# Maxima tiles one unit sooner, an eleventh expert buffer, and six second-half maxima of the first pair in its prologue

## What was changed

The maxima of the next pair begin at unit 2 of a step instead of unit 3, and the row of a first half is transposed one unit sooner (in step 0 it stays at unit 9). In the prologue (s = -1) six tiles of the second half of pair 0 are added at units 9 and 10; the cluster products, their copies and the argmax of pair 1 move back behind them, with its one-hot transposes at unit 2 of step 0; pair 0's second row is formed at unit 2 of step 0 instead of 4; the preparation of pair 2 shifts by two units. SyncE sends a second-half row ahead of the raw weight loads. ScalarE's first four weight splits move from units 8..11 to 4..7. At the end the ring has eleven buffers: `wex` lies in what was the attention output's place and is loaded once the slot sums are formed, and other buffers are laid out anew. The transposes of the combination weights move behind expert units 5, 6 and 7, and the first `pick` product goes ahead of the last expert unit.

```diff
-    W_FIRST = (8, 9, 10, 11)
+    W_FIRST = (4, 5, 6, 7)
-    NRING = NEARLY + NCK + NWEB + 1
+    NRING = NEARLY + NCK + NWEB + 2
...
-        hrel = sb("hrel", [P, NG, F2])
-        hT = sb("hT", [P, NG, KF2, P])
...
+        wex = sb("wex", [P, KD * F2])
+        hrel0 = sb("hrel0", [P, F2])
+        hT0 = sb("hT0", [P, KF2, P])
...
         def clbank(r, h):
-            return zbank if r == 0 and h == 1 else misc
+            return zbank if r <= 1 and h == 1 else misc
+        def prep_place(s, u):
+            return u - 2 if s == 0 else u
-        OFF = 3
+        OFF = 2
         def max_tiles(s, u):
             if s == -1:
-                return [(0, 3 * (u - 4) + j) for j in range(3)] if 4 <= u < 8 else []
-            if s == 0 and u < 4:
-                return [(0, NHM + 3 * u + j) for j in range(3)]
-            if s == 0 and u < 6:
-                return [(1, 3 * (u - 4) + j) for j in range(3)]
+                k0 = 3 * (u - 4) if u < 8 else 3 * (u - 5)
+                return [(0, k0 + j) for j in range(3)] if 4 <= u < 8 or u in (9, 10) else []
+            if s == 0 and u < 2:
+                return [(0, NHM + 6 + 3 * u + j) for j in range(3)]
+            if s == 0 and u < 11:
+                return [(1, 3 * (u - 5) + j) for j in range(3)] if u >= 5 else []
...
         def max_row(s, u):
-            if s == 0 and u == 4:
+            if s == 0 and u == 2:
                 return 0, 1
-            if 0 <= s < NP - 1 and u == 9:
+            if 0 <= s < NP - 1 and u == (9 if s == 0 else OFF + 6):
                 return s + 1, 0
...
         def sync_moe(sp):
             sp.wait_ge(lg_ready, 1)
+            load_ew(sp, NRING - 2)
+            sp.wait_ge(si_ready, 1)
             load_ew(sp, NRING - 1)
             for L in range(NRING, len(EW)):
                 sp.wait_ge(ew_used, L - NRING + 1)
                 load_ew(sp, L)
...
-            for L in range(9, LAST + 1):
+            for L in range(9, LAST):
                 layer2(L)
-            for g in range(NG):
-                pe.wait_ge(so_set, g + 1)
-                last = pe.matmul(bank[7][0:96, :], pick[:, g, :, :], so[:, g, :], start=(g == 0), stop=(g == NG - 1))
+            pick_slots(0)
+            layer2(LAST)
+            last = pick_slots(1)
...
                         for e in range(WS * s, WS * (s + 1)):
                             keep_split(sp, e)
-                        if WS * (s + 1) < NHALF:
-                            for e in range(WS * (s + 1), WS * (s + 2)):
-                                load_raw(sp, e)
+                    if s >= 1:
+                        send_m(sp, s, 1)
+                    if s >= 0 and WS * (s + 1) < NHALF:
+                        for e in range(WS * (s + 1), WS * (s + 2)):
+                            load_raw(sp, e)
...
-                    if s >= 1:
-                        send_m(sp, s, 1)
...
-                        if s == -1 and u == 9:
+                        if s == -1 and u == 8:
                             act.wait_ge(filled, NFILL)
                             send_m(act, 0, 0)
-                        if s == 0 and u == 5:
+                        if s == 0 and u == 3:
                             send_m(act, 0, 1)
```

More of the change, by code:

```diff
@@ L104, in clustered_attention_rational_ffn_soft_moe @@
         xs.close()
-        hrel = sb("hrel", [P, NG, F2])
-        hT = sb("hT", [P, NG, KF2, P])
-        cT = sb("cT", [3 * SLOTS, NTILE, P], F32R)
-        beside = sb("beside", [P, KD * B * S - NG * F2 - NG * KF2 * P - NTILE * P])
+        wex = sb("wex", [P, KD * F2])
+        hrel0 = sb("hrel0", [P, F2])
+        hT0 = sb("hT0", [P, KF2, P])
+        assert KD * F2 + F2 + KF2 * P == KD * B * S
         phi_sb = sb("phi_sb", [P, KD, SLOTS])
@@ L150, in clustered_attention_rational_ffn_soft_moe @@
         web = sb("web", [P, NWEB, KD * F2])
-        wec = sb("wec", [P, NCK, KD * F2])
+        wec = [sb("wec0", [P, KD * F2])]
+        mid = ExitStack()
+        wec.append(sb("wec1", [P, KD * F2], F32, mid))
+        mid.close()
+        hrel1 = sb("hrel1", [P, F2])
+        hT1 = sb("hT1", [P, KF2, P])
+        cT = sb("cT", [3 * SLOTS, NTILE, P], F32R)
+        beside = sb("beside", [P, KD * F2 - F2 - KF2 * P - NTILE * P])
+        wec.append(sb("wec2", [P, KD * F2]))
+        assert NCK == 3
+        hrel, hT = (hrel0, hrel1), (hT0, hT1)
         assert KD * F2 == 2 * KD * TOK
@@ L183, in clustered_attention_rational_ffn_soft_moe @@
         s3 = sb("s3", [3 * SLOTS, DM], F32R)
-        so = hrel[:, 0, :].rearrange("p (g n) -> p g n", n=DM)
+        so = wec[2][:, 0:NG * DM].rearrange("p (g n) -> p g n", n=DM)
         cex = lgT[:, :].rearrange("p (t c s) -> p t c s", c=NCH, s=SLOTS)
@@ L203, in clbank @@
         def clbank(r, h):
-            return zbank if r == 0 and h == 1 else misc
+            return zbank if r <= 1 and h == 1 else misc
         def ohbank(r, h):
-            return obank if r == 0 and h == 1 else misc
+            return obank if r == 0 and h == 1 else zbank if r == 1 and h == 1 else misc
+        def prep_place(s, u):
+            return u - 2 if s == 0 else u
         mxrow = mbank[1][0:T, HALF:HALF + P]
-        OFF = 3
+        OFF = 2
         def max_tiles(s, u):
             if s == -1:
-                return [(0, 3 * (u - 4) + j) for j in range(3)] if 4 <= u < 8 else []
-            if s == 0 and u < 4:
-                return [(0, NHM + 3 * u + j) for j in range(3)]
-            if s == 0 and u < 6:
-                return [(1, 3 * (u - 4) + j) for j in range(3)]
+                k0 = 3 * (u - 4) if u < 8 else 3 * (u - 5)
[4 more added lines that the diff above has]
+                return [(1, 3 * (u - 5) + j) for j in range(3)] if u >= 5 else []
             if 0 <= s < NP - 1 and u >= OFF:
@@ L315, in ew_buf @@
             if b_ < NEARLY + NCK:
-                return wec[:, b_ - NEARLY, :]
+                return wec[b_ - NEARLY][:, :]
             if b_ < NEARLY + NCK + NWEB:
                 return web[:, b_ - NEARLY - NCK, :]
-            return wet[:, :]
+            return wet[:, :] if b_ == NEARLY + NCK + NWEB else wex[:, :]
         def load_ew(sp, L, part=range(4)):
@@ L447, in combination_transposed @@
                 for c in range(NCH):
-                    last = pe.transpose(bank[5 + i_ % 2][0:96, c * P:(c + 1) * P], c3[:, i_, c, :].bitcast(F32), ident[:, :])
+                    last = pe.transpose(bank[6 - i_ % 2][0:96, c * P:(c + 1) * P], c3[:, i_, c, :].bitcast(F32), ident[:, :])
                 last.then_inc(cT_ready, 1)
@@ L468, in turn @@
                         last = pe.transpose(bank[3 + half][:, f * P:(f + 1) * P],
-                                            hrel[:, g, (4 * half + f) * P:(4 * half + f + 1) * P], ident[:, :])
+                                            hrel[g][:, (4 * half + f) * P:(4 * half + f + 1) * P], ident[:, :])
                     last.then_inc(hT_ready, 1)
@@ L475, in layer2 @@
                     pe.wait_ge(hT_set, 2 * (g + 1))
+                    pe.wait_ge(cT_set, 2 + g)
                 if L < LAST:
@@ L482, in layer2, with pick_slots @@
                         pe.wait_ge(last_in[j], 16)
-                    last = pe.matmul(bank[5 + g][32 * j:32 * j + 32, :], hT[:, g, 2 * c4 + f, 32 * j:32 * j + 32],
+                    last = pe.matmul(bank[5 + g][32 * j:32 * j + 32, :], hT[g][:, 2 * c4 + f, 32 * j:32 * j + 32],
                                      w[:, j, f, :], start=(c4 == 0 and f == 0), stop=(c4 == 3 and f == 1))
                 last.then_inc(ew_used, 1)
[L487 to L493, removed]
+            def pick_slots(g):
+                pe.wait_ge(so_set, g + 1)
+                return pe.matmul(bank[7][0:96, :], pick[:, g, :, :], so[:, g, :], start=(g == 0), stop=(g == NG - 1))
+            for L in range(5):
+                layer1(L)
             turn(0)
             layer1(5)
+            combination_transposed(0)
+            layer1(6)
+            combination_transposed(1)
+            layer1(7)
             combination_transposed(2)
-            layer1(6)
-            layer1(7)
-            pe.wait_ge(cT_set, TH)
             layer2(8)
             turn(1)
-            for L in range(9, LAST + 1):
+            for L in range(9, LAST):
                 layer2(L)
-            for g in range(NG):
-                pe.wait_ge(so_set, g + 1)
-                last = pe.matmul(bank[7][0:96, :], pick[:, g, :, :], so[:, g, :], start=(g == 0), stop=(g == NG - 1))
+            pick_slots(0)
+            layer2(LAST)
+            last = pick_slots(1)
             last.then_inc(sf_ready, 1)
@@ L532, in relu @@
                 for n1 in range(N1):
-                    act.activation(hrel[:, g, n1 * DM:(n1 + 1) * DM], H1[g][n1][:, :], ACT.Relu).then_inc(h1_set, 1)
+                    act.activation(hrel[g][:, n1 * DM:(n1 + 1) * DM], H1[g][n1][:, :], ACT.Relu).then_inc(h1_set, 1)
             def combination_out(i_):
@@ L537, in combination_out @@
```

(65 more changed lines are left out.)

## What the kernel has to compute

```python
# 1 clustered attention: 2 batches x 8 heads, 768 positions, width 64, 16 clusters per head
q_assign = argmax(q_n @ c_n.T); k_assign = argmax(k_n @ c_n.T)      # normalised q, k, centroids
scores = where(q_assign == k_assign, (q @ k.T) / 8, -1e9)
scores = scores - scores.max(-1); attn = exp(scores); attn /= attn.sum(-1) + 1e-9
x = attn @ v                                        # -> 1536 tokens x 512
# 2 rational FFN: 512 -> 2048 -> 512
h = x @ w_in
g = (a0 + a1*h + a2*h**2 + a3*h**3) / (1 + |b0|*|h| + |b1|*h**2 + 1e-6)
x = g @ w_out
# 3 soft mixture of experts: 8 experts, 4 slots each, inner width 1024
logits = x @ phi
slot_input = softmax(logits, tokens).T @ x
slot_out[e] = relu(slot_input[e] @ w1[e]) @ w2[e]
out = softmax(logits, slots) @ slot_out
```

## Where the time went without the edit

| | us or share |
|---|---|
| median of 3 runs | 645.97 (645.65 to 651.95) |
| profiled execution: own time, span | 650.24, 648.4 |
| TensorE matmul busy | 584.7 (90%) |
| TensorE weight load busy | 391.9 (60%) |
| VectorE busy | 460.3 (71%) |
| ScalarE busy | 354.4 (55%) |
| GpSimd busy | 190.8 (29%) |
| mean granted TensorE clock | 0.975 |

### Profiler output for the unedited kernel

The page is one execution under the profiler, slowest core; times in us unless marked ns, Lnnn a source line. Parts: engine busy times, 40 slices in busy tenths (PEclk is TensorE's granted clock), DMA queues, the critical chain, the costliest instruction groups (busy, mean ns, idle before and its releaser), DMA issues.

```text
span 648.4 us, 8492 instructions
## 1 busy us (share of the span) xinstructions
PE 584.7 (90%) x2893; PEld 391.9 (60%) x2893; DVE 460.3 (71%) x788; ACT 354.4 (55%) x644; POOL 190.8 (29%) x140
## 2 busy tenths in 40 slices
PE   3668899989898989899999999999999999978974
PEld 1345555546464645544788887888888888853311
DVE  4556567656766656576899999999999999953103
ACT  5225466646666655575766666666666666631202
POOL 8535486848585849550000000000000000000000
PEclk9999799979999989899999999999999999998988
DMA  7788677876868483236277777675556755595985
GB/s 158 204 187 276 172 229 197 250 177 192 234 200 228 158 220 132 77 131 259 97 288 289 285 289 289 241 256 195 191 191 224 293 194 194 191 326 200 386 315 194
DMA packets 74986, 142.79 MB, mean 220 GB/s; under 512 B 31840, under 2 KB 42176, under 8 KB 68800
## 3 DMA queue, kind: packets, MB, share of 16 engines
q1 hardware_dynamic: 71640, 141.43, 66.6%
q10 hardware_dynamic: 3304, 0.83, 0.7%
HBM read 101.81 MB, written 19.92 MB: 188 GB/s over the span
## 4 chain that ended last, share of the span: by engine, by line
PE 53%; DVE 16%; POOL 9%; issue 7%; DMA 5%; SPq 4%; ACT 4%; DVEq 0%; POOLq 0%; ACTq 0%
PE bank L789 13%; PE bank L776 13%; PE bank L1057 7%; PE bank L1071 6%; POOL psm L923 5%; PE bank L1034 4%; DMA ops<-mrow 3%; POOL ops L947 3%; PE bank L457 2%; DVE hd L732 2%; DVE gh L729 2%; DVE hd L735 2%; DVE gl L738 2%; DVE hw L712 2%; DMA wec<-in_moe_w_dram 2%
## 5 line engine op out<-in xcount | busy, mean ns | idle before, releaser
L1306 DVE TENSOR_REDUCE pmax<-bank 128x1 f32<-128x384 f32 x192 | 103.5, 553 | 71.3 <-PE bank L1034 71.0
L776 PE MATMUL bank<-xhl,wr 128*128 128x512 f32 x576 | 138.5, 390 | 0.0
L1153 ACT ACTIVATE pr<-bank 128x384 f32<-128x384 f32 x192 | 91.2, 495 | 70.1 <-PE bank L1057 67.1
L1057 PE MATMUL bank<-ops 128*128 128x384 f32 x384 | 111.3, 376 | 16.4 <-DMA ops<-mrow 16.4
L776 PEld LDWEIGHTS bank<-xhl,wr 128*128 128x128 f32 x576 | 107.9, 188 | 23.7 <-DMA wr<-w_kept_dram 0.7
L789 PE MATMUL bank<-wr,gh 128*128 128x512 f32 x384 | 118.4, 389 | 0.0
L923 POOL TENSOR_TENSOR psm<-pr,psm 128x768 f32<-128x768 f32 x56 | 102.3, 1826 | 23.6 <-ACT pr L1153 21.9
L1057 PEld LDWEIGHTS bank<-ops 128*128 128x128 f32 x384 | 67.1, 198 | 48.9 <-DMA ops<-mrow 21.9
L1071 PE MATMUL bank<-pr,vn 128*64 128x384 f32 x384 | 86.4, 530 | 0.0
L789 PEld LDWEIGHTS bank<-wr,gh 128*128 128x128 f32 x384 | 72.1, 188 | 14.9
L789 PE MATMUL bank<-wr,gl 128*128 128x512 f32 x192 | 75.2, 391 | 4.2 <-DVE gl L738 2.9
(11 more groups left out here) (156 smaller groups left out, 673.7 us busy)
## 6 DMA issues: line engine op xcount, KB each, us to landing
wr<-w_kept_dram SPq DMA_DIRECT2D x48, 1024.0 KB, 4.8
w_kept_dram<-wsplit SPq DMA_DIRECT2D x32, 512.0 KB, 4.5
wea<-in_moe_w_dram SPq DMA_DIRECT2D x32, 512.0 KB, 6.1
wec<-in_moe_w_dram SPq DMA_DIRECT2D x20, 512.0 KB, 6.7
ops<-hi SPq DMA_DIRECT2D x48, 192.0 KB, 4.2
wraw<-in_moe_w_in_dram SPq DMA_DIRECT2D x16, 256.0 KB, 5.2
wraw<-in_moe_w_out_dram SPq DMA_DIRECT2D x16, 256.0 KB, 5.5
web<-in_moe_w_dram SPq DMA_DIRECT2D x8, 512.0 KB, 7.0
```

Source lines behind the costliest of these rows:

```text
L776: last = pe.matmul(hbank[n % HB][:, :], wr[:, n % WR, 0, w_, kd * P:(kd + 1) * P], xhl[:, c, x_, kd, :], start=(i_ == 0), stop=(i_ == len( ...
L1057: last = pe.matmul(dst, ops[:, i % OPR, head, kk, kt * P:(kt + 1) * P], ops[:, i % OPR, head, qq, h * HALF:(h + 1) * HALF], start=(kk == K ...
L1153: act.activation(pr[:, n % PR, head, :], sbank[e % SR][:, 0:HALF], ACT.Exp, scale=SCALE).then_inc(exp_done, 1)
L1306: dve.tensor_reduce(pmax[:, half, rest // 2, rest % 2:rest % 2 + 1], mbank[n % 2][:, 0:HALF], AX.X, ALU.max).then_inc(mx_taken, 1)
```

## On the chip

Run time went down by 3.3%.

| | before | after |
|---|---|---|
| median of 4 runs, us | 648.96 (645.65 to 654.89) | 628.49 (625.68 to 628.68) |
| ratio, with its 95% interval | | 0.9665 (0.9577 to 0.9752) |
| profiled execution: time, span, us | 650.24, 648.4 | 628.58, 626.8 |
| first scores to first FFN matmul, us | 44.9 to 305.5 = 260.6 | 42.3 to 288.1 = 245.8 |
| FFN to the first transpose of its output, us | 267.2 | 267.2 |

The account below looks back on a forecast made before the run. TensorE, busy 90% of the span, sets the time and only its waits can be won: 4.3 + 1.5 - 0.5 + 9 + 8 = 22.3, less 1.5 for new stalls, so 645.97 - 20.8 = 625.2 us, range 617 to 636.

Parts of the forecast that it names:

- What bounds the kernel: Where the change acts, TensorE sets the time, busy for 90% of the span; only its waiting time can be won.
- The middle, 9 us: Seven waits for the row, 12.1 us: row formed one unit sooner and sent ahead of raw loads wins 9 us.
- The early part: Before 80 us: 4.3 us of wait and 1.5 us ahead of the scores won, less 0.5 and 1.5 us.
- 4.3 us of wait gone: Early scores: the wait for the first pair's second row goes, as the row is formed two units sooner; 4.3 us.
- 1.5 us won ahead of the scores: Before the first scores: pair 1's cluster products and argmax leave the stretch before 45.21 us, winning 1.5 us.
- 0.5 and 1.5 us given back: Losses: 0.5 us for one-hot work now inside pair 0, 1.5 us for new stalls of pair 2.
- stalls of pair 2's one-hot codes: Pair 2's one-hot codes come two units later, so new stalls cost 1.5 us.
- The end, 8 us: Experts at the end: earlier weight stream 4 us, higher clock 3.6 us, pick product 0.5 us; together 8 us.
- 4 us of earlier stream: End: eleventh buffer loads from the slot sums' end, 590.8 not 595.0 us, so the load stream ends about 4 us sooner.
- 3.6 us of clock behind the last wait: End: two units after the wait took 7.17 us; a shorter stall should leave the clock high, 3.6 us more.
- The 0.5 us for the pick product: End: one product of the pick is taken ahead, winning 0.5 us.
- The way to the other side, 654 us: First splits wait for loads, later tiles for one-hot rows, clock drops: 654 us; slower by over 1% given 0.02.

## Afterwards

### Why the prediction was right in its total and wrong in its terms

The main cause of the measured outcome is one moved line: SyncE now sends a pair's second-half row of maxima ahead of the raw weight loads and the load of v. Put alone into the kernel before, it gave 633.4 us where the kernel before took 647.0 (ratio 0.979), 13.6 of the 20.5 us of the whole change; taken alone out of the changed kernel, it brought 628.5 to 656.0. Here is why. The row is two transfers of 1.5 KB, but behind four raw loads of 256 KB and v's 384 KB it took 5.2 to 5.9 us to land; in pair 6, which loads no v, 2.9 and 3.6 us (in the kernel before and in that with the row put back); in pair 7, which has no loads ahead, 1.7 to 2.6. With the raw loads cut to a quarter of their bytes, in the same order and number, it landed in 2.6 us in pair 1, and the waits fell from 15.6 us to 2.8. The Trainium skill, in "DMA: Bandwidth & Descriptors", section "Queues, rings and completion order", says that on each DMA engine "descriptors are consumed in ring order"; the trace of the kernel before agrees as far as the raw loads go. The row that landed at 133.9 us came 1.2 us behind the last of them (132.7), though v's load, issued just ahead of the row, landed 1.2 us after it (135.1).

Point by point, with what the forecast of 625.2 us (617 to 636) said and the runs showed:

- **What bounds the kernel: TensorE, and what can be won is its waiting.** Right. Its busy time fell by 7.5 us all the same, 5.6 of it behind the first copy of a half's output, where the granted clock rose from 0.97 to 0.99 with the waits gone. Over the whole kernel the mean clock did not rise (0.975 and 0.973).
- **The middle, 9 us.** The mechanism was half right and the size was off: 16.3 us measured. It named both the earlier tiles and the earlier place on the queue. With the tiles one unit later again the kernel took 630.1 us, no difference that the runs resolve, and the moved line alone, in the kernel before, shortened the middle as much as the whole change did (218.4 and 218.1 us, from 234.4), so the place on the queue did it. The term was too small for two reasons. The waits went almost whole, 12.1 to 1.1 us, though the row was issued only about 1.1 us late before; the forecast held 3.1 us of them back for SyncE's wait for GpSimd's splits, and had no term for the bytes ahead. And behind the waits the clock had fallen: the granted clock of the middle was 0.97 before and 0.99 after, and the busy time of its 1126 matmuls fell by 5.6 us. In the run with the row put back the clock was 0.93. The Trainium skill, in "TensorE: Matmul & The Clock Gate", section "What's actually happening", says that the gate follows "how busy the PE has been recently"; the trace agrees: each of the three drops to 1.2 GHz begins just behind a wait of 2.0 to 2.5 us, none comes behind the four waits of 0.6 to 1.9 us, and none where the waits are gone.
- **The early part: 4.3 us of wait gone, 1.5 us won ahead of the scores, 0.5 and 1.5 us given back, 3.8 in all.** This is the step that failed. The wait did go, and the scores did start 2.6 us sooner, but a new wait of 7.2 us came at 63 us, and of the whole only 1.1 us was left at the first copy of a half's output. Even that is not clear of noise: the kernel before with only the moved line, which has the same program up to there, reached this copy at 69.9 us, against 71.1 and, after the change, 70.0. The forecast had looked for stalls of pair 2's one-hot codes and not at SyncE, which issues in program order: pair 1's codes, moved from 46.0 us to 51.8, held back everything queued behind them, the raw weight loads last (from 58.4 to 63.1). ScalarE splits such a load ahead of the copy that TensorE needs. In the kernel before this load had landed only 2.7 us ahead of the row, so even unmoved it would have left a part of the wait; how much is not shown. With those loads issued while SyncE was idle, the wait was 2.7 us and the kernel took 623.2 us. That is the changed kernel less 5.3 us.
- **The end, 8 us.** 4.2 measured. The first term, 4 us of earlier stream, was right: with the eleventh load held until the first unit was used, 3.5 of it went back (36.5 to 40.0 us) and the kernel took 633.3. The second, 3.6 us of clock behind the last wait, was wrong. It read the landing at 626.7 us as the end of the stream, but the last unit's four loads went on landing until 632.0. The clock did drop there before (0.50 of full from 626.7 to 630.0 us), and after the change it stays at full; but that work was hidden behind the loads. The experts' last product ended 1.9 us behind the last landing before and 2.0 after (610.4 us), and with the last unit's matmuls in another order it ended no sooner (629.0 us for the kernel). The 0.5 us for the pick product cannot be seen.
- **The way to the other side, 654 us.** It did not happen in this form: ScalarE did wait for the first raw loads, 2.5, 2.1 and 1.2 us before 32 us, ahead of the first row, but that row was still issued 5.0 us sooner than before (34.9 against 39.9 us). A like chain happened at the next four splits, and is the 7.2 us above. Without the moved line the kernel took 656.0 us, close to that figure, but by another way: waits for the row of maxima.

So the total came out close by luck, because the errors cancelled: the middle gave 7 us more than forecast, the early part and the end 3 and 4 us less. What is not separated: which part of the row's lateness comes from the four stores of split weights ahead of it, which stayed ahead in every run; which of the other changes makes the old order 10 us dearer in the middle than it was in the kernel before; and whether the earlier tiles matter in a kernel where SyncE's queue is shorter.

### What to carry to other kernels

A short transfer that a busy engine waits for belongs ahead of bulk transfers on the same queue; its price behind them is the time of their bytes (here some 3 us for 1.4 MB), not only the time to issue them. When work is moved later, follow the queue that waits for it: whatever stands behind that wait moves too, and may be the input of an engine far away. Price a recurring wait with the slower clock that follows it; here 11.0 us less of waits in the middle came with 5.6 us less busy time, and brought 16.3. And before a wait is counted as gain, look at which wait stands right behind it: here another input landed only 2.7 us sooner.

### What the runs showed of the hardware that was not expected

- With the row behind the loads in the changed kernel, six waits of 0.8 to 3.7 us in 245 us of attention went with a mean granted clock of 0.93 in place of 0.99, and the busy time for the same 1126 products rose from 213.5 to 225.2 us: 11.6 us beside 15.6 us of waits.
- The last load of a stream at 387 GB/s landed at 610.4 us, some 2 us behind the point where the DMA share fell from 1.05 to 0.63 (608) and 1.4 us behind the one where it fell to 0.13 (609).
- A load of 384 KB issued ahead of two transfers of 1.5 KB on the same queue landed 1.2 us behind them (135.1 and 133.9 us in the kernel before).
